# Strassen's method for the first products of two dense layers, on blocks of 768 tokens

## The diff under test

For a pair of hidden tiles and one batch of 768 tokens, the first product is a product of 2 by 2 blocks: the weights are cut into two halves of the model width and two hidden tiles, the activations into the same halves and two sets of 384 tokens. Seven block products (the form with 15 additions and subtractions) take the place of eight. The sums of weight blocks are made on GpSimd in every step, those of activations once per block of 768 tokens, those of the products on VectorE, with one copy on ScalarE. The seven products alternate between two PSUM banks; the second products of the step before lie between them, in pieces of 512 and 256 columns (first layer) or 512 (second layer), into six accumulators. The high parts of the weights are cast on ScalarE instead of VectorE. The loops of the layers are written out: 4 blocks (two layers, two batches) of 8 steps.

```diff
+SIDE = 384
+STEPS = FT // 2
+BLOCKS = 4
+LAST_STEP = BLOCKS * STEPS
+A_PARTS = 4
+PRODUCTS = ((0, 0, 1, True), (4, 5, 3, True), (1, 4, 1, False), (2, 2, 2, True), (5, 1, 3, False), (6, 3, 4, True), (3, 6, 2, False))
...
-        h_ps = [s_ps[0][:, 0:N], s_ps[0][:, N:2 * N], s_ps[1][:, 0:N], s_ps[1][:, N:2 * N]]
-        acc_ps = [pt_ps[0][:, :], pt_ps[1][:, :], pt_ps[2][:, :], o_ps[:, :]]
+        h_ps = [s_ps[0][:, 0:SIDE], s_ps[0][:, N:N + SIDE]]
+        acc = [s_ps[1][:, 0:N], s_ps[1][:, N:2 * N], pt_ps[0][:, :], pt_ps[1][:, :], pt_ps[2][:, :], o_ps[:, :]]
...
+        def tile_source(k, m):
+            return (bank(k, 0), c12[:, :], u4[:, :], u2[:, k % 2])[m]
...
@@ GpSimd @@
+            for k in range(LAST_STEP):
+                e, step = k // STEPS, k % STEPS
+                if k + 1 < LAST_STEP:
+                    a_first_sums(k + 1)
+                if k > 1:
+                    w_out_low(2 * k - 1)
+                if k + 1 < LAST_STEP:
+                    a_low(k + 1, 0)
+                    a_last_sums(k + 1)
+                if k:
+                    w_out_low(2 * k)
+                if k + 1 < LAST_STEP:
+                    for part in (1, 2, 3):
+                        a_low(k + 1, part)
+                if k == 0:
+                    x_sum(PAIRS - 1)
+                    x_scaled(PAIRS - 1)
...
@@ ScalarE @@
+            for k in range(LAST_STEP):
+                if k:
+                    tile(k - 1, 3)
...
+                x1_copy(k)
+                if k + 1 < LAST_STEP:
+                    a_high(k + 1, 0)
+                if k:
+                    w_out_high(2 * k)
+                tile(k, 0)
+                if k == 0:
+                    o_copy(NH - 1, 1)
+                if k + 1 < LAST_STEP:
+                    for part in (1, 2, 3):
+                        a_high(k + 1, part)
...
+                        b_high(e + 1, i)
+                tile(k, 1)
+                tile(k, 2)
+                if k:
+                    w_out_high(2 * k + 1)
...
@@ VectorE @@
+            for k in range(LAST_STEP):
+                if k:
+                    hidden(k - 1, 3)
...
+                u2_sum(k)
...
+                        b_low(e + 1, i)
+                u4_sum(k)
+                hidden(k, 0)
+                c12_sum(k)
+                c22_sum(k)
+                hidden(k, 1)
+                c21_sum(k)
+                hidden(k, 2)
...
@@ TensorE @@
+            def product(k, i):
+                e, (a, b, part, opens) = k // STEPS, PRODUCTS[i]
+                dst = bank(k, i in (1, 3, 4))
+                pe.wait_ge(a_ready, A_PARTS * k + part)
...
+                if i == 0 and k:
+                    pe.wait_ge(sums_done, N_SUMS * (k - 1) + C12)
+                if i == 1 and k:
+                    pe.wait_ge(sums_done, N_SUMS * (k - 1) + C21)
+                if i == 2:
+                    pe.wait_ge(x1_copied, k + 1)
+                if i == 3:
+                    pe.wait_ge(sums_done, N_SUMS * k + U2)
+                if i == 4:
+                    pe.wait_ge(sums_done, N_SUMS * k + U4)
+                if i == 5:
+                    pe.wait_ge(hid_ready, N_TILES * k + 1)
+                if i == 6:
+                    pe.wait_ge(sums_done, N_SUMS * k + C22)
+                a_h, a_l, b_h, b_l = a_hi[k % 2], a_lo[k % 2], b_hi[e % 2], b_lo[e % 2]
+                for d in range(2):
+                    pe.matmul(dst, a_h[:, a, d], b_h[:, b, d], start=opens and d == 0, stop=False, skip_group_check=True)
+                    pe.matmul(dst, a_h[:, a, d], b_l[:, b, d], start=False, stop=False, skip_group_check=True)
+                    last = pe.matmul(dst, a_l[:, a, d], b_h[:, b, d], start=False, stop=d == 1, skip_group_check=True)
+                last.then_inc(products, 1)
...
+            def step_of(k):
+                u = 0
+                for i in range(N_PRODUCTS):
+                    product(k, i)
+                    if k - 1 < 2 * STEPS:
+                        for _ in range((1, 1, 0, 2, 1, 2, 1)[i]):
+                            second_wide(k - 1, u)
+                            u += 1
                     else:
+                        for _ in range((2, 1, 0, 3, 2, 3, 1)[i]):
+                            second_out(k - 1, u)
+                            u += 1
...
-            mlp_loop(pe, group, first_group)
-            second_product(1, 2 * CHUNKS * FT - 1, 3, False, True, final=True)
+            product(0, 2)
+            product(0, 3)
+            out_product(NH - 1, 1, 0)
+            product(0, 4)
+            out_product(NH - 1, 1, 1)
+            product(0, 5)
+            out_product(NH - 1, 1, 2)
+            product(0, 6)
+            pe.wait_ge(o_copied, 2 * NH)
+            for k in range(1, LAST_STEP):
+                step_of(k)
+            for u in range(2 * NT):
+                second_out(LAST_STEP - 1, u)
```

More of the change, by code:

```diff
@@ L16 @@
 TOKENS = B * S
-CHUNKS = TOKENS // N
-GROUP = 4
-GROUPS = FT // GROUP
 SCALE = float(D) ** -0.5
@@ L71, in sb @@
                 return nc.alloc_sbuf_tensor_at(name, shape, dt, offset=where[name])
-            return nc.alloc_sbuf_tensor_at(name, shape, dt, offset=where[over] + skip)
+            where[name] = where[over] + skip
+            return nc.alloc_sbuf_tensor_at(name, shape, dt, offset=where[name])
         arena_start = -(-nc.sbuf_base // 64) * 64
@@ L110, in build @@
         p_lo = sb("p_lo", [P, NT, NT, P], f32r)
+        v_cat = sb("v_cat", [P, 2, NT, 2, D], f32r)
         o_sb = sb("o_sb", [P, 3, S], f32)
         o_low = sb("o_low", [P, S], f32)
[L114 to L124, removed]
+        probs = [sb(f"probs{p}", [P, S], f32) for p in range(2)]
         cent = sb("cent", [P, D], f32, over="p_hi")
@@ L198, in build @@
         x_f_ready = sem("x_f_ready")
[L199 to L204, removed]
+        b0_sum = sem("b0_sum")
+        b0_hi_ready = sem("b0_hi_ready")
+        b0_ready = sem("b0_ready")
+        b_sum = sem("b_sum")
+        b_hi_ready = sem("b_hi_ready")
+        b_ready = sem("b_ready")
+        a_sum = sem("a_sum")
+        a_hi_ready = sem("a_hi_ready")
+        a_ready = sem("a_ready")
+        w_out_hi_ready = sem("w_out_hi_ready")
+        w_out_ready = sem("w_out_ready")
+        products = sem("products")
+        x1_copied = sem("x1_copied")
+        sums_done = sem("sums_done")
         act_step = sem("act_step")
@@ L295, in last_unit, with load_w_in, load_w_out @@
             return (NT * (j + 1) - 1) // UNIT
[L297 to L324, removed]
         @block.sync
         def _(sp):
[L329 to L337, removed]
+            def load_w_in(k, a):
+                f = k % STEPS * 2 + a
+                sp.dma_start(w_in_raw[k % 2][:, a].rearrange("p j e f -> p (j e f)"), w_in_v[k // (2 * STEPS)][f]).then_inc(w_in[k % 2], 16)
+            def load_w_out(q):
+                sp.dma_start(w_out_raw[:, q % 2], w_out_v[q // (2 * FT)][q % FT]).then_inc(w_out[q % 2], 16)
             def load_qk(n):
@@ L428, in _, with store @@
             inverses_out(NH - 1)
[L429 to L432, removed]
             inverses_in(NH - 1)
             move_output(NH - 1)
[L436 to L458, removed]
+            def store(e):
+                for m in range(NT):
+                    sp.wait_ge(y_ready, NT * (e - 2) + m + 1)
+                    sp.dma_start(out_v[NT * (e - 2) + m], y_out[:, m]).then_inc(stored, 16)
+            for k in range(LAST_STEP):
+                if k + 2 < LAST_STEP:
+                    sp.wait_ge(a_ready, A_PARTS * (k + 1))
+                    load_w_in(k + 2, 0)
+                    load_w_in(k + 2, 1)
+                for q in (2 * k + 2, 2 * k + 3):
+                    if q < 2 * LAST_STEP:
+                        sp.wait_ge(w_out_ready, q - 1)
+                        load_w_out(q)
+                if k == 3 * STEPS:
+                    store(2)
+            store(3)
+            sp.wait_ge(stored, 16 * 2 * NT)
         @block.gpsimd
@@ new lines, in b0_t4, with b0_head @@
+            def b0_t4(e):
+                pool.wait_ge(b0_sum, N_B_SUMS * e + 3)
+                pool.wait_ge(b0_ready, B_OPERANDS * e + 5)
+                pool.tensor_tensor(xf[:, e, 1, 0:SIDE], xf[:, e, 1, 0:SIDE], xf[:, e, 1, SIDE:S], ALU.subtract).then_inc(b0_sum, 1)
+            def b0_head(n):
+                e, part = (n - 6) // 4, (n - 6) % 4
+                if part == 0:
+                    b0_split(e, 0)
+                    b0_t1(e)
+                    b0_t3(e)
+                    b0_split(e, 1)
+                elif part == 1:
+                    b0_t2(e)
+                    b0_split(e, 2)
+                elif part == 2:
+                    b0_split(e, 3)
+                    b0_split(e, 4)
+                    b0_t4(e)
+                    b0_split(e, 5)
+                else:
+                    b0_split(e, 6)
@@ L523, in _, with first_weights, first_w_out @@
+            def first_weights():
+                a_first_sums(0)
```

(215 more changed lines are left out.)

375 lines of the change are left out of this document (180 added, 195 removed).

## The program it belongs to

```python
def reference(...):
    attn_out = _attn_ref(q, k, v, centroids)      # (2, 8, 768, 64)
    x = attn_out.transpose(0, 2, 1, 3).reshape(1536, 512)
    h = x @ moe_w_in                              # (512, 2048)
    x = (np.maximum(h, 0.0) + np.log1p(np.exp(-np.abs(h)))) @ moe_w_out
    h = x @ moe2_w_in
    return (h * np.clip(h + 3.0, 0.0, 6.0) / 6.0) @ moe2_w_out
```

## Where the time went without the edit

| engine | busy us (share of the span) | instructions |
|---|---|---|
| TensorE matmul | 762.2 (99%) | 3986 |
| TensorE weight load | 649.1 (84%) | 3986 |
| VectorE | 458.8 (60%) | 821 |
| ScalarE | 332.5 (43%) | 622 |
| GpSimd | 399.9 (52%) | 330 |

### Its profile

The page is one execution under the profiler, slowest core; times in us unless marked ns, Lnnn a source line. Parts: engine busy times, 40 slices in busy tenths (PEclk is TensorE's granted clock), DMA queues, the critical chain, the costliest instruction groups (busy, mean ns, idle before and its releaser), DMA issues.

```text
span 770.3 us, 12657 instructions
## 1 busy us (share of the span) xinstructions
PE 762.2 (99%) x3986; PEld 649.1 (84%) x3986; DVE 458.8 (60%) x821; ACT 332.5 (43%) x622; POOL 399.9 (52%) x330
## 2 busy tenths in 40 slices
PE   8999999999999999999999999999999999999998
PEld 7999999899988878888888888888888888888886
DVE  6889889989985555463545544463544444444443
ACT  5788888888886333343344434321111111121111
POOL 6547757656873473535454544445454444444451
PEclk9999999999999999999999999999999999999999
DMA  7577776688653323232323232332323332334311
GB/s 201 131 184 171 166 186 166 168 192 208 171 138 97 120 83 96 95 109 83 105 86 109 82 109 82 109 108 86 108 83 109 137 110 84 107 92 154 94 43 55
DMA packets 52667, 92.66 MB, mean 120 GB/s; under 512 B 9584, under 2 KB 15952, under 8 KB 52624
## 3 DMA queue, kind: packets, MB, share of 16 engines
q1 hardware_dynamic: 52480, 91.83, 41.9%
q10 hardware_dynamic: 144, 0.30, 0.1%
HBM read 64.42 MB, written 4.67 MB: 90 GB/s over the span
## 4 chain that ended last, share of the span: by engine, by line
PE 74%; issue 1%; ACT 1%; DVE 1%; POOL 0%; ACTq 0%; POOLq 0%
PE pt_ps L1052 25%; PE s_ps L1026 11%; PE s_ps L1027 11%; PE s_ps L1028 11%; PE o_ps L1052 8%; PE o_ps L1013 3%; PE pt_ps L993 2%; PE s_ps L979 1%; PE s_ps L981 1%; PE s_ps L936 0%; ACT y_out L713 0%; POOL w_out_lo L580 0%; DVE hid_hi L885 0%; ACT probs L628 0%; PE pt_ps L1036 0%
## 5 line engine op out<-in xcount | busy, mean ns | idle before, releaser
L579 POOL TENSOR_TENSOR w_in_lo<-w_in_raw,w_in_hi 128x512 fp32r<-128x512 f32 x92 | 118.7, 1290 | 278.0 <-DVE w_out_hi L827 278.0
L1026 PE MATMUL s_ps<-x_hi,w_in_hi 128*128 128x512 f32 (+1 forms) x384 | 149.8, 390 | 0.7 <-POOL w_out_lo L580 0.5
L1027 PE MATMUL s_ps<-x_lo,w_in_hi 128*128 128x512 f32 (+1 forms) x384 | 149.4, 389 | 0.0
L1028 PE MATMUL s_ps<-x_hi,w_in_lo 128*128 128x512 f32 (+1 forms) x384 | 149.4, 389 | 0.0
L697 ACT ACTIVATE act_b<-s_ps,three 128x512 f32<-128x512 f32 x48 | 33.1, 690 | 214.4 <-PE s_ps L1028 214.4
L580 POOL TENSOR_TENSOR w_out_lo<-w_out_raw,w_out_hi 128x512 fp32r<-128x512 f32 x92 | 119.0, 1293 | 0.0
L881 DVE SCALAR_TENSOR_TENSOR hid_f<-act_b,s_ps 128x512 f32<-128x512 f32 x48 | 33.0, 688 | 134.1 <-ACT act_b L697 134.1
L811 DVE TENSOR_TENSOR p_lo<-pt_ps,p_hi 128x512 fp32r<-128x512 f32 x144 | 98.3, 686 | 22.0 <-ACT p_hi L637 19.0
L879 DVE SCALAR_TENSOR_TENSOR hid_f<-s_ps,act_b 128x512 f32<-128x512 f32 x48 | 33.2, 692 | 126.7 <-ACT act_b L692 126.7
L637 ACT ACTIVATE p_hi<-pt_ps 128x512 fp32r<-128x512 f32 x144 | 85.8, 597 | 31.7 <-PE pt_ps L993 31.7
L686 ACT ACTIVATE act_a<-s_ps 128x512 f32<-128x512 f32 x48 | 28.7, 598 | 152.5 <-PE s_ps L1028 152.5
(11 more groups left out here) (147 smaller groups left out, 1391.7 us busy)
## 6 DMA issues: line engine op xcount, KB each, us to landing
w_in_raw<-in_w_in SPq DMA_DIRECT2D x96, 256.0 KB, 2.6
w_out_raw<-in_w_out SPq DMA_DIRECT2D x96, 256.0 KB, 2.8
qk_raw<-in_qk SPq DMA_DIRECT2D x16, 384.0 KB, 3.5
v_raw<-in_v SPq DMA_DIRECT2D x16, 192.0 KB, 4.0
kb<-qk_lo SPq DMA_DIRECT2D x16, 192.0 KB, 2.9
inv_all<-inv_dram SPq DMA_DIRECT2D x16, 192.0 KB, 3.6
o_low<-o_sb SPq DMA_DIRECT2D x16, 192.0 KB, 3.4
out_y<-y_out SPq DMA_DIRECT2D x12, 256.0 KB, 3.1
```

Of the source, the lines that this page charges most:

```text
L579: pool.tensor_tensor(w_in_lo[:, s], w_in_raw[:, s], w_in_hi[:, s].bitcast(f32), ALU.subtract).then_inc(wl_ready, 1)
L1026: pe.matmul(h_ps[j], w_in_hi[:, j, d], hi, start=d == 0, stop=False)
L1027: pe.matmul(h_ps[j], w_in_hi[:, j, d], lo, start=False, stop=False)
L1028: last = pe.matmul(h_ps[j], w_in_lo[:, j, d], hi, start=False, stop=d == DT - 1)
```

## Forecast, written ahead of the run

TensorE was taken to bound the two layers: 772.6 us before, less 18.6 for the matmuls, plus 3 for the first layer's start and 1 for block changes and the fuller GpSimd, makes 758 us, range 752 to 768.

## Timing with the edit

Run time went up by 0.77%.

The changed kernel takes 778.24 us (777.86 to 779.76, 4 runs) against 772.72 us beside it: a ratio of 1.0077, interval 1.006 to 1.0095. It is slower, where 758 us was predicted. The profiled execution took 778.5 us.

What follows compares the result with a forecast made beforehand.

Steps and rivals of the forecast that it cites:

- The matmuls: TensorE in the two layers: 0.1775 us per 384 columns, 0.35 us per 512 with 256; steps of 15.86 and 15.62 us.
- Strassen's saving: Two layers: seven block products replace the work of eight, narrower matmuls eating part; 503.7 us, 18.6 us less than before.
- the load of VectorE: Each step of the layers: old durations scaled by width give about 9.5 us of VectorE work in 15.9 us.
- the steady wait of TensorE: Steps of the layers: none expected, as sums freeing the two banks come 1 us or more before TensorE needs them.
- the way to a slower kernel: Layers: a late sum in each step, 1 us of wait in each of 32 steps, 790 us; slower by over 0.2%: 0.09.
- the start of the first layer: First layer's start, no second products between sums, second tile's activation behind weight splits: some 4 us instead of 1 us of gaps.
- the block changes: Block changes, together with the fuller GpSimd in heads 6 to 13 of attention: about 1 us given back.

## Afterwards

### Why the prediction was wrong

**The main cause.** VectorE is held up by GpSimd. An instruction of VectorE whose operands all lie in SBUF waits while GpSimd's instruction runs (a subtraction of 384 columns took 1.55 us instead of 0.56), and the changed kernel lets the two run side by side where the old one let them take turns. VectorE then delivers late the sums and low halves that TensorE needs. With GpSimd's instructions of the steps from the third on cut to 8 or 16 columns, in the same number and order, the kernel took 761.3 us instead of 778.2; with GpSimd's last attention sums cut as well it took 758.2 us. That is 20.0 us, nearly all of the distance between the measured time and the predicted 758 us. In the traces 13.9 us of it lie in the steps from the third on and 5.3 us in the second step. These two kernels leave results out: they show what the meeting costs, and are no faster kernels.

**The matmuls were counted right.** The prediction took 0.1775 us for 384 columns and 0.35 us for 512 and 256 together, and got steps of 15.86 and 15.62 us, 18.6 us less in all. Undisturbed steps took 15.79 and 15.72 us: 504.2 us in 32 steps against 522.2 us for the old 96 tiles, 18.0 us less. Strassen's saving is there.

**The step that failed is the load of VectorE.** The prediction scaled the old durations by width, got about 9.5 us of VectorE work in a step of 15.9 us, concluded that the sums come 1 us or more ahead, and so put the steady wait of TensorE at nothing. The steps from the third on took 14.1 us more than undisturbed ones. Those durations came from a kernel in which the two engines hardly met (not one of 85 such subtractions had a GpSimd instruction beside it): GpSimd waited for VectorE's cast of the weights in every tile (243 of the 460 us from 300 to 760 us) and worked while VectorE waited for ScalarE. The change gives the casts to ScalarE, and GpSimd no longer follows VectorE. In the changed kernel VectorE's subtraction of 384 columns took 0.558 us with no GpSimd instruction beside it and 1.55 us with GpSimd at work all the time; its cast 0.36 and 1.06 us; a sum with one operand in PSUM 0.55 us either way. From 300 to 400 us VectorE was busy 82 us, and 59 us with the small GpSimd instructions: 59% of a step is 9.4 us, what the prediction had without the meeting. So the work was sized rightly, and the waiting that comes on top of it was left out.

The Trainium skill, "SBUF — State Buffer", section "Who interferes with whom", says that a VectorE instruction with two SBUF inputs contends with a GpSimd instruction that reads SBUF, that a cast can too, that the later of the two blocks fully, and that an instruction with at most one SBUF input outside the two-port modes does not contend. The trace agrees for all three kinds: 1.55 against 0.558 us, 1.06 against 0.36, and 0.55 in either case.

**How it reaches TensorE.** The prediction named the way to a slower kernel, a sum that comes late because two banks carry seven products through three engines, and priced it at 1 us in each of 32 steps. It came as 14.1 us in the steps from the third on, in the first three blocks only. Some 1.7 us of it is the lower TensorE clock after one wait of 2.9 us. The last block has the same long subtractions (1.01 us on average) and no wait, so the long subtractions alone do not make a sum late. That block prepares no operands for a next one, and three things are missing in it: VectorE's splits of them, GpSimd's sums of 768 columns for them (1.85 to 2.04 us each) and ScalarE's casts; VectorE's casts are shorter there too (0.43 us, against 0.62 to 0.80 in the other blocks). Only the splits were tried apart: made small, with GpSimd untouched, they brought the excess down to 9.8 us and the time to 773.5 us (in the run that was profiled the clock did not fall after that wait, which makes 1.7 us of the difference). With GpSimd made small and these splits whole, the excess was 0.2 us. How the remaining 9.8 us divide between GpSimd's sums and its other instructions is not shown.

**The start.** The prediction allowed 4 us for the start of the first layer, where no second products lie between the sums. The second step took 8.9 us more than its 15.79: waits of 4.6 and 2.3 us, and some 1.7 us of lower clock after the first. A good part is VectorE behind GpSimd again, whose sum and scaling of the last heads (1.92 and 2.37 us) met a subtraction and a combined maximum and addition:

```profile
257.63 2.04 DVE L1136 TENSOR_TENSOR hid_lo<-hid,hid_hi 128x384 fp32r<-128x384 f32 x1
...
260.06 2.12 DVE L1128 SCALAR_TENSOR_TENSOR hid<-u,hid 128x384 f32<-128x384 f32 x1
```

```profile
257.33 1.92 POOL L530 TENSOR_TENSOR o_sb<-o_sb,o_low 128x768 f32<-128x768 f32 x1
259.38 2.37 POOL L539 TENSOR_TENSOR xf<-o_sb,inv_all 128x768 f32<-128x768 f32 x1
```

These lines are VectorE and GpSimd in time in the changed kernel, start and duration in us. With these GpSimd instructions small as well as those of the steps, the second step was 3.6 us over, near what was allowed: the first wait was 3.2 us, the second was gone, and the clock did not fall. Half of the rest hangs on ScalarE's order, which does a copy and three casts before the second tile's activation. Changed alone it did not clearly help (776.5 against 778.2 us, with overlapping intervals, and a second step only 0.75 us shorter), because the wait moved to the next product; with GpSimd out of the way it brought 1.8 us (756.4 against 758.2).

**What stays open.** The small instructions also free GpSimd itself. No wait of ScalarE or VectorE from 270 to 750 us in the changed kernel names GpSimd as its end, and TensorE's largest waits end with VectorE, so its own lateness is not seen in the trace; but a run in which GpSimd works as long without reading SBUF was not made. From the start of attention's second head to that of its last it took 1.5 us longer than before (200.25 against 198.74 us), and 200.1 to 200.7 us in the two runs with small GpSimd instructions that keep the order of the first step; so it belongs to the new work in attention, and its cause was not tried apart. The prediction had allowed about 1 us for this and the block changes together.

### What to carry to other kernels

A duration read from a trace holds for the neighbours it had there: before scaling VectorE's times into a fuller schedule, see whether GpSimd was running beside those instructions, and charge an SBUF-only VectorE instruction the rest of GpSimd's when they will meet. A free engine is not free capacity if its work holds up the engine that feeds the bottleneck; VectorE and GpSimd at 60% and 52% became 79% and 70%, and it was their meeting, not either share, that cost the time. Sums that read one operand from PSUM lost nothing beside GpSimd (0.55 us either way); casts and SBUF subtractions would be better placed in its waits, which was not tried.

### What the runs showed of the hardware

A VectorE instruction with all operands in SBUF that began while a GpSimd instruction ran took the rest of that instruction and nearly its own time: for 65 subtractions of 384 columns (0.558 us undisturbed) the rest and 0.41 us, for 49 casts (0.36 us undisturbed) the rest and 0.22 us at the median.

A wait of TensorE cost more than its length at two places of the changed kernel. Right after the wait of 4.6 us the granted clock was 0.50 for 3.4 us, which makes the 0.91 from 250 to 270 us. The first matmuls of 512 columns started 0.43 us apart instead of 0.235, as they do at the lower of the two clock levels (1.2 GHz):

```profile
259.72 0.67 PE L1334 MATMUL s_ps<-hid_hi,w_out_hi 128*128 128x512 f32 x1 [4.62 <-DVE hid_lo L1136]
260.19 0.63 PE L1335 MATMUL s_ps<-hid_lo,w_out_hi 128*128 128x512 f32 x1
260.62 0.63 PE L1336 MATMUL s_ps<-hid_hi,w_out_lo 128*128 128x512 f32 x1
```

These are TensorE's instructions in time in the changed kernel. The clock was 0.50 for 3.4 us once more, from 563.7 us, half a microsecond after the end of a wait of 2.9 us for the sum of the fourth product. The window around it (stretch, its length, busy us of TensorE, weight load, VectorE, ScalarE and GpSimd, then the granted clock, 0.97, and the share and GB/s of the DMA):

```profile
550.00:600.00 50.00, 47.10 (x227) 42.05 (x226) 40.53 (x54) 20.28 (x37) 38.87 (x32) 0.97 0.19 59
```

Half the clock for 3.4 us is about 1.7 us lost at each place, by estimate. A third such stretch, at 17.6 us, lies in attention and is in no other profile of this case. The length of a wait alone did not decide it: with GpSimd's instructions of the steps and its last attention sums made small, the first of these waits was 3.2 us, more than the 2.9 us here, and the profile's granted clock was 1.00 over the whole span.
